# Query steps: ScalarE copies the router's columns out of the sums' bank behind its squares, into a buffer of two units

**Profiler page.** How to read it: one execution, slowest core, us unless ns; L and a number is a source line. 1 busy time by engine, 2 the same in 40 slices (tenths; PEclk the granted TensorE clock), 3 DMA queues, 4 the chain that set the end, 5 groups by cost and what they waited for, 6 DMA issues and landing times.

```text
span 1468.7 us, 46643 instructions
## 1 busy us (share of the span) xinstructions
PE 1367.6 (93%) x14154; PEld 1063.0 (72%) x14155; DVE 1073.6 (73%) x4263; ACT 879.4 (60%) x2431; POOL 565.5 (39%) x609
## 2 busy tenths in 40 slices
PE   8898798887799999999999999899999999999995
PEld 7788687776576767676767677667777777677773
DVE  4359999989888888888888887765555555555553
ACT  5366465545477777777767676555555555455553
POOL 1005666666633333333333333334333333333333
PEclk9989899877999999999999999999999999999998
DMA  5745574332411222222222111221111111111110
GB/s 178 226 166 166 170 208 126 108 105 68 140 56 53 78 58 74 58 72 53 74 58 58 44 44 51 62 90 50 46 49 49 47 44 50 44 48 48 47 52 25
DMA packets 78619, 118.98 MB, mean 81 GB/s; under 512 B 13072, under 2 KB 44538, under 8 KB 78538
## 3 DMA queue, kind: packets, MB, share of 16 engines
q1 hardware_dynamic: 58553, 74.01, 18.0%
q0 software_dynamic: 19840, 43.99, 9.3%
q10 hardware_dynamic: 144, 0.00, 0.0%
HBM read 77.59 MB, written 41.01 MB: 81 GB/s over the span
## 4 chain that ended last, share of the span: by engine, by line
PE 50%; DVE 31%; issue 10%; ACT 4%; DVEq 3%; DMA 1%; POOL 0%; ACTq 0%; SPq 0%; POOLq 0%
PE ps L1827 7%; PE ps L1828 7%; PE ps L1829 7%; PE ps L1809 7%; PE ps L1811 7%; PE ps L1810 6%; DVE arena L1448 5%; PE ps L1598 2%; PE ps L1752 2%; DVEq L1363 2%; DVE arena L1307 1%; PE ps L1623 1%; DVE W L918 1%; ACT W L633 1%; DVE W L1118 1%
## 5 line engine op out<-in xcount | busy, mean ns | idle before, releaser
L781 ACT ACTIVATE arena<-ps 128x512 f16<-128x512 f32 x736 | 431.4, 599 | 357.6 <-PE ps L1811 350.7
L1448 DVE SCALAR_TENSOR_TENSOR arena<-ps,arena 128x512 f16<-128x512 f32 x736 | 494.3, 686 | 189.6 <-ACT arena L781 176.3
L1827 PE MATMUL ps<-W,arena 128*128 x2944 | 537.1, 221 | 16.2 <-DVE arena L1448 13.9
L1828 PE MATMUL ps<-W,arena 128*128 x2944 | 535.8, 221 | 0.0
L1829 PE MATMUL ps<-W,arena 128*128 x2944 | 535.4, 221 | 0.0
L1827 PEld LDWEIGHTS ps<-W,arena 128*128 128x128 f16 x2944 | 288.2, 98 | 93.6 <-issue 35.4
L1828 PEld LDWEIGHTS ps<-W,arena 128*128 128x128 f16 x2944 | 288.3, 98 | 60.3 <-issue 0.3
L573 POOL DMA_INDIRECT sorted<-arena,posi x184 | 179.8, 977 | 334.7 <-DVE posi L1011 285.3
L573 POOL DMA_INDIRECT out<-kT,posi x184 | 178.7, 971 | 327.9 <-DVE posi L1392 276.4
L1829 PEld LDWEIGHTS ps<-W,arena 128*128 128x128 f16 x2944 | 288.5, 98 | 0.0
L1809 PE MATMUL ps<-arena,W 128*128 128x512 f16 x736 | 281.1, 382 | 7.3 <-DVE arena L1307 3.1
(11 more groups left out here) (252 smaller groups left out, 2065.9 us busy)
## 6 DMA issues: line engine op xcount, KB each, us to landing
arena<-sorted SPq DMA_DIRECT2D x96, 260.0 KB, 2.7
W<-in_k SPq DMA_DIRECT2D x28, 384.0 KB, 3.6
W<-in_v SPq DMA_DIRECT2D x28, 384.0 KB, 4.9
W<-in_q SPq DMA_DIRECT2D x28, 384.0 KB
wst<-in_moe_w SPq DMA_DIRECT2D x16, 512.0 KB, 4.3
wst<-in_moe_w POOLq DMA_DIRECT2D x16, 512.0 KB, 4.6
sorted<-padrow SPq DMA_DIRECT2D x18, 260.0 KB, 3.0
sorted<-arena,posi POOLq DMA_INDIRECT x184
```

What stands on the lines that cost most here:

```text
L781: act.activation(hh[c], ps[:, c % 4, :], ACT.Relu).then_inc(f.hhi, 1)
L1448: STT(hl[c], ps[:, c % 4, :], 0.0, hh[c], ALU.max, ALU.subtract).then_inc(f.hlo, 1)
L1827: mm(out, hh[c][:, at], wh, start=first, stop=False, skip_group_check=True)
L1828: mm(out, hh[c][:, at], wl, start=False, stop=False, skip_group_check=True)
```

**Timings so far.**

| What | Value |
|---|---|
| median of three runs | 1464.72 us |
| profiled execution: time, span | 1470.31 us, 1468.7 us |
| granted TensorE clock, mean | 0.964 of full speed |
| TensorE matmul busy | 1367.6 us, 93% |
| VectorE busy | 1073.6 us, 73% |
| ScalarE busy | 879.4 us, 60% |
| GpSimd busy | 565.5 us, 39% |
| logit copies (L1108), 60 | first at 89.7 us, last at 371.8 us, 169 to 180 ns each |

**Task.**

```python
# q, k, v: (2, 11456, 128), agents: (2, 49, 128), E = 8 experts, F = 1024
agent_v = softmax(agents @ k.T * scale) @ v          # sm() adds 1e-9 to the sum
attn    = softmax(q @ agents.T * scale) @ agent_v
x = attn.reshape(22912, 128)
# first routed feed-forward: cosine router with temperature, top 1
xn = x / (norm(x) + 1e-6);  en = emb / (norm(emb) + 1e-6)
logits = xn @ en.T / tau;   e = argmax(logits);  gate = softmax(logits)[e]
x = gate * (relu(x @ w1[e]) @ w2[e])
# second one: router is a plain matrix, logits = x @ w_gate, else the same
```

**Patch.** ScalarE copies the router's nine columns of each of three tiles with one instruction behind the half's three squares, and the signal `sq`, which the last square gave, is given by that copy. VectorE's `logit_copy` is gone; `route_first` waits for `sq` itself. `lg` has room for two units, and ScalarE waits, in a unit's first half, for the one-hot of the unit two before (`oh`).

```diff
-        lg = sb("lg", [P, UT, E + 1])
+        lg = sb("lg", [P, 2, UT, E + 1])
...
                     last = act.activation(sq_q[:, at * D:(at + 1) * D], out_tile(h, c), ACT.Square,
                                           accum_out=t4[:, (18, 27)[t % 2], at:at + 1])
-                last.then_inc(RT[0].sq, 1)
+                if h % 2 == 0 and t >= 2:
+                    act.wait_ge(RT[0].oh, t - 1)
+                at = h % 2 * HT
+                act.activation(lg[:, t % 2, at:at + HT, :], ps[:, out_bank(h), 0:HT * X]
+                               .rearrange("p (c k) -> p c k", k=X)[:, :, D:X], ACT.Copy).then_inc(RT[0].sq, 1)
...
-            def logit_copy(h):
-
-                dve.wait_ge(RT[0].sq, h + 1)
-                at = h % 2 * HT
-                ch(dve.tensor_copy(lg[:, at:at + HT, :], ps[:, out_bank(h), 0:HT * X]
-                                   .rearrange("p (c k) -> p c k", k=X)[:, :, D:X]))
-
...
                 nt, mine = UT, t % 2
+                dve.wait_ge(RT[0].sq, 2 * t + 2)
                 ch.wait()
                 norm_guard(nt, (18, 27)[mine], ch)
-                ch(RED(tv(11, nt), lg[:, :, 0:E], AX.X, ALU.max))
-                ch(TS(tv(22, nt), lg[:, :, E], 1e-9, None, ALU.add))
+                ch(RED(tv(11, nt), lg[:, mine, :, 0:E], AX.X, ALU.max))
+                ch(TS(tv(22, nt), lg[:, mine, :, E], 1e-9, None, ALU.add))
                 ch.wait()
                 norm_bits(nt, ch)
-                ch(TT(cv(2, nt), lg[:, :, 0:E], bc_e(tv(11, nt), E), ALU.subtract))
+                ch(TT(cv(2, nt), lg[:, mine, :, 0:E], bc_e(tv(11, nt), E), ALU.subtract))
...
-                if 0 <= g - 4 < HALVES:
-                    logit_copy(g - 4)
                 if g % 2 and 0 <= (g - 5) // 2 < UNITS:
                     route_first((g - 5) // 2)
...
                 if c == 0:
-                    logit_copy(HALVES - 1)
                     route_first(UNITS - 1)
```

**Effect.** Change in run time: -0.30%.

The changed kernel takes 1463.52 us (median of 20 runs, 1459.52 to 1466.9). The kernel before, timed beside it in 20 runs, takes 1467.95 us (1464.06 to 1475.56). The ratio is 0.9970, 95% interval 0.9959 to 0.9981, so the change is worth 4.4 us, and the interval reaches from 2.8 to 6.0 us. The forecast was 1456.8 us, 7.9 us under the 1464.72 us that were known then. Of the 6.7 us between forecast and measurement, 3.2 us are the kernel before, whose first three runs were low, and 3.5 us are the gain, of which about half came.

What follows compares the result with a forecast made beforehand. VectorE was taken to bound the query steps; 6.3 us (odd) plus 3 to 6 us (even) gave 9 to 12 us, less a fifth to a quarter for TensorE, about 8 us: 1456.8 us, range 1451.5 to 1462.5.

Steps and rivals of the forecast that it cites:

- The main cause of the gain: Query steps: taking the logit copy off VectorE, the bounding engine, shortens its queue by 9 to 12 us in all.
- ScalarE's copy: Query steps, between squares and next exponentials: 60 copies of some 0.23 us, 14 us, absorbed by the exponentials' idle time.
- The strongest case against: Query steps: ScalarE's copy delays exponentials by 0.23 us each, 14 us against 10 gained, about 1469 us; no separate chance given.
- The price in an even step: VectorE's copy between route_second and the next step's maximum: 0.1 to 0.2 us, 3 to 6 us over 30 steps.
- an odd step: VectorE's copy right ahead of the routing: 0.21 us goes, 30 times, 6.3 us.
- 9 to 12 us leave the queue, less a fifth to a quarter for TensorE: Query steps: odd and even copies together free 9 to 12 us on VectorE; after the deduction about 8 us.
- the forecast's deduction of a fifth to a quarter: Query steps: a fifth to a quarter of the gain taken off for steps that TensorE bounds.

**Why the prediction had the sign right and the size wrong.**

**The main cause of the gain: VectorE's queue is shorter by the copies.** This held. The forecast said that the copies leave the queue of the engine that sets the pace. With VectorE's copy put back beside ScalarE's the kernel took 1470.26 us, 1.0013 of the kernel before, while the changed kernel takes 0.9970 of it. VectorE is busy 45.93 of 50 us in the stretch from 250 to 300 us, and it stands still waiting for TensorE only 14.8 us in 290.

**ScalarE's copy was forecast to be free, and is.** The forecast put it at 0.23 us, 14 us over 60 copies, hidden in the idle time before the exponentials. It lasts 0.206 us, but starts under the end of the instruction ahead of it, and ScalarE's busy time rose by 5.5 us only. Two more of them per half, which raised it by another 9.4 us, left the time at 0.9969 of the kernel before. The idle time before the exponentials went from 87.0 to 76.8 to 64.8 us instead. The strongest case against, that the copy delays the loop and the time is 1469 us, did not occur.

**The price in an even step was too high.** The forecast put 0.1 to 0.2 us on the copy in an even step, 3 to 6 us in all. (A step here runs from one half's score difference on VectorE to the next; the routing stands in the odd ones.) In the trace before, the copy of an even step and the operation behind it start 0.09 us apart:

```profile
343.55 0.17 DVE L1108 COPY lg<-ps 128x27 f32<-128x27 f32 x1
343.64 0.27 DVE L927 TENSOR_SCALAR W<-ps,wsc 128x64 f16<-128x64 f32 x1
```

Nothing there needs the copy's result, and the next operation starts while the copy still runs; in 20 of the 27 even steps counted below it starts 0.09 or 0.10 us behind it. In an odd step the engine waited for its own copy, and the start-to-start time was 0.21 us, as forecast. With 28 odd and 27 even steps (VectorE waits for TensorE in the first four, and they did not change) the full price is 28 x 0.21 + 27 x 0.09 = 8.3 us, not 9 to 12.

**The step that failed: "9 to 12 us leave the queue, less a fifth to a quarter for TensorE".** Of the 8.3 us, 4.2 us came. Two things took the other 4.1 us.

First, about 2.8 us in the 43 steps in which VectorE does not wait for TensorE. This is a term that the forecast did not have. VectorE's small one-source operations on SBUF are held while a GpSimd scatter runs, until that scatter ends. The scatters follow each other every 1.27 us, where nothing delays them, from a signal that VectorE gave in the step before, so their ends do not move forward with the routing: in the odd step read closely, one began 0.62 us behind the difference before the change and 0.71 us after it. What the routing gains ahead of such an end is lost waiting for it: in one odd step an operation that takes 0.17 to 0.20 us was stretched to 0.46 us, up to the scatter's end, and the step became 0.06 us longer, not 0.21 us shorter. The stretches add up to 7.5 us after against 5.9 us before, and before they cost nothing: rewritten without them, the kernel before had the same length in the steps without a wait for TensorE. In the step read closely a later operation started 1.67 us behind the difference with the stretch and without it. Rewriting these operations with two sources, same values, took the stretches away (31 to 1 in the kernel before, 34 to at most 1 after). It left the kernel before at 0.9998 of its time, and the change made on top of it brought the time to 0.9955. In odd steps without a wait for TensorE the change was then worth 4.2 us in 22 steps where it had been worth 2.7 in 23. The even steps lost 0.7 us of 1.8 and lose next to nothing when rewritten. Some 0.4 us in the odd steps stay unexplained. The step by step readings, from one execution of each kernel, carry this; the whole-kernel ratios agree in direction, but their intervals overlap.

The Trainium skill, "SBUF — State Buffer", section "Who interferes with whom", says that VectorE in a two-port mode and GpSimd hold a shared pair of ports in turn, for a whole instruction, and that copies, casts and `tensor_scalar` can enter such a mode while a two-source operation meets only GpSimd's reads. This case's traces agree as far as they go: 31 one-source operations stretched, 30 of them to a scatter's end, and one stretch of 0.07 us left with two sources. The modes and the ports themselves show in no trace here. Its example is a DMA held by VectorE; here VectorE is the one that is held.

Second, about 1.3 us in the 12 steps in which VectorE waits for TensorE, for which the forecast's deduction of a fifth to a quarter was made. They gave 0.4 us in sum, where the full price would be 1.7. Two of them swing by far more than a copy and nearly cancel, and the granted clock of TensorE differs at the same places: 1.6 us less where the stretch from 100 to 110 us had a granted clock of 0.67 before and 1.00 after, 1.3 us more where the stretch from 170 to 180 us had 1.00 before and 0.83 after. The kernel before, then the kernel after:

```profile
100.00:110.00 10.00, 9.49 (x62) 9.32 (x63) 7.09 (x33) 6.91 (x27) 0.00 (x0) 0.67 0.19 63
170.00:180.00 10.00, 8.17 (x73) 7.11 (x72) 9.55 (x52) 6.38 (x24) 6.47 (x6) 1.00 0.41 104
```

```profile
100.00:110.00 10.00, 9.20 (x84) 8.85 (x85) 8.64 (x45) 7.76 (x33) 0.00 (x0) 1.00 0.39 131
170.00:180.00 10.00, 9.26 (x69) 8.57 (x70) 8.35 (x44) 6.65 (x26) 6.49 (x6) 0.83 0.60 190
```

The first of the two does not go by the length of VectorE's queue: that step took 5.6 us in the kernel before and in both rewritten kernels, one of which lacks VectorE's copy, and 4.0 us in the changed kernel, in the one with three ScalarE copies and in the one in which both engines copy. From 100 to 110 us the granted clock was 0.67 to 0.86 in the three executions with the long step and 1.00 in the three with the short one. Which of the two comes first was not tried. In the execution with the three ScalarE copies the steps with a wait gave 2.0 us, 1.6 of them in this same step. So the size of this part changes from one execution to the next and is not settled.

**The rest of the miss is the base.** The 1464.72 us from which the forecast subtracted was the median of three runs; twenty gave 1467.95 us. The forecast range ended at 1462.5 us, 1.0 us below the measured time.

**What to carry to other kernels.**

Before pricing an operation that leaves a full engine, take the start-to-start time to the next one: here it was 0.21 us where the engine waited for the result and 0.09 us where it did not, for the same 0.17 us copy. Then look for operations that last longer than their kind and for what their common end coincides with; a chain that is held to another engine's beat does not get shorter by what is removed ahead of the hold, even if the profile shows no idle time. When work moves to another engine, read its start-to-start time there too: ScalarE's 0.206 us copy added 0.09 us. And a gain of half a per cent needs a base measured better than three runs that spread by half a per cent.

**What was not expected of the hardware.**

- VectorE's 128x6 and 128x48 one-source operations on SBUF (0.16 to 0.20 us) were stretched by up to 0.29 us until the running GpSimd scatter (0.97 us) ended; the same values computed by two-source operations were not, with at most one exception, of 0.07 us, in the 59 intervals of each rewritten kernel.
- The hold seems to work the other way too. In the kernel after, up to the last score difference, 16 scatters took 1.08 to 1.78 us instead of 0.97. For 13 of them VectorE's 1.28 us splitting of weights (L922, two SBUF sources) was running at the start, and the four longest, 1.77 and 1.78 us, began 0.34 or 0.35 us after it did. This was read from the trace alone and not tried.
- In the kernel in which both engines copy, a second semaphore wait stands directly behind another on VectorE, and the next operation starts 0.28 or 0.29 us after the copy instead of 0.21 or 0.22. That the wait costs these 0.07 us was also read from the traces alone.
